# Attention blocks beside a chunk stage: scores and values two blocks at a time, transposes on their own

**Trace summary.** One profiled execution on the slowest core, in us unless ns is written; L12 is line 12 of the kernel. 1 busy time (PEld: TensorE's weight loads), 2 busy tenths in 40 slices (PEclk: granted clock), 3 DMA queues, 4 the chain that ended last, 5 costly groups with the idle time before them and its releaser, 6 DMA issues.

```text
span 700.7 us, 14661 instructions
## 1 busy us (share of the span) xinstructions
PE 693.4 (99%) x5043; PEld 630.1 (90%) x5044; DVE 369.1 (53%) x696; ACT 269.3 (38%) x653; POOL 106.4 (15%) x173
## 2 busy tenths in 40 slices
PE   8999999999999999999999999999999999999997
PEld 6899999999999999999999998888888888888885
DVE  5598547257255626624653578745466544652111
ACT  5546342233243233314322254454455635542121
POOL 7110001000100000010010001222122222212211
PEclk9999999999999999999999999999999999999999
DMA  8972102311401230230017043854456644411110
GB/s 327 342 259 100 45 27 86 118 40 52 138 27 37 101 106 27 72 118 28 24 54 255 16 166 136 286 165 153 145 173 230 208 160 159 155 35 45 33 45 30
DMA packets 29917, 82.76 MB, mean 118 GB/s; under 512 B 3565, under 2 KB 3693, under 8 KB 29872
## 3 DMA queue, kind: packets, MB, share of 16 engines
q1 hardware_dynamic: 24832, 66.66, 28.2%
q0 software_dynamic: 5040, 15.47, 6.4%
HBM read 72.68 MB, written 10.49 MB: 119 GB/s over the span
## 4 chain that ended last, share of the span: by engine, by line
PE 96%; DMA 2%; SPq 1%; issue 0%; POOLq 0%; ACT 0%; ACTq 0%
PE bank L489 29%; PE bank L491 28%; PE bank L490 28%; PE bank L615 3%; PE bank L778 3%; PE bank L591 3%; DMA qk<-in_qk 2%; PE bank L756 1%; PE bank L603 1%; PE bank L738 1%; SPq L403 0%; SPq L390 0%; SPq L399 0%; PE bank L733 0%; POOLq L82 0%
## 5 line engine op out<-in xcount | busy, mean ns | idle before, releaser
L489 PE MATMUL bank<-Wh,abh 128*128 128x272 f32 (+1 forms) x288 | 84.3, 293 | 0.0
L491 PE MATMUL bank<-Wh,abl 128*128 128x272 f32 (+1 forms) x288 | 82.0, 285 | 0.0
L1141 DVE TENSOR_TENSOR wbuf<-raw,wbuf 128x1024 f32 (+1 forms) x64 | 75.3, 1221 | 12.5 <-ACT wbuf L906 12.4
L490 PE MATMUL bank<-Wl,abh 128*128 128x272 f32 (+1 forms) x288 | 81.7, 284 | 0.0
L1340 DVE TENSOR_TENSOR hTl<-bank,hTh 128x512 fp32r<-128x512 f32 x44 | 28.4, 686 | 97.1 <-ACT hTh L954 97.1
L1162 DVE TENSOR_TENSOR ab_f<-bank,a_sb 128x384 f32<-128x384 f32 x48 | 26.8, 558 | 93.6 <-PE bank L491 92.8
L489 PE MATMUL bank<-wbuf,hTh 128*128 (+1 forms) x176 | 70.7, 402 | 0.0
L489 PE MATMUL bank<-wbuf,xsTh 128*128 (+1 forms) x176 | 70.4, 400 | 0.0
L491 PE MATMUL bank<-wbuf,hTl 128*128 (+1 forms) x176 | 68.8, 391 | 0.0
L491 PE MATMUL bank<-wbuf,xsTl 128*128 (+1 forms) x176 | 68.6, 390 | 0.0
L490 PE MATMUL bank<-wbuf,xsTh 128*128 (+1 forms) x176 | 68.6, 390 | 0.0
(11 more groups left out here) (208 smaller groups left out, 1442.1 us busy)
## 6 DMA issues: line engine op xcount, KB each, us to landing
raw<-in_expert_w SPq DMA_DIRECT2D x64, 512.0 KB, 4.4
qk<-in_qk SPq DMA_DIRECT2D x24, 448.0 KB, 4.0
vv<-in_v SPq DMA_DIRECT2D x24, 384.0 KB, 3.1
x_rows<-x_sb POOLq DMA_DIRECT2D x18, 256.0 KB, 2.6
w3r<-in_w3T SPq DMA_DIRECT2D x5, 512.0 KB, 3.6
wo<-in_w_out SPq DMA_DIRECT2D x8, 256.0 KB, 8.3
woT<-in_w_outT SPq DMA_DIRECT2D x4, 512.0 KB, 8.7
w1r<-in_w SPq DMA_DIRECT2D x4, 512.0 KB, 4.6
```

The lines of the kernel that those rows point to most:

```text
L489: pe.matmul(dst, lh, rh, start=first, stop=False)
L490: pe.matmul(dst, lh, rl, start=False, stop=False)
L491: return pe.matmul(dst, ll, rh, start=False, stop=last)
L1141: dve.tensor_tensor(wbuf[:, bass.ds(wcol(e, part, 1, c * PC), PC)], raw[part * NP1 + c][:, :], f32(wbuf[:, bass.ds(wcol(e, part, 0, c * PC ...
```

**Starting point.**

| what | value |
|---|---|
| median of three runs | 703.11 us |
| the profiled execution, its own time | 702.73 us |
| its span in the profile | 700.7 us |
| TensorE busy | 693.4 us, 99% |
| VectorE busy | 369.1 us, 53% |
| ScalarE busy | 269.3 us, 38% |
| GpSimd busy | 106.4 us, 15% |
| chain of waits that ended last | TensorE 96%, DMA 2% |
| granted TensorE clock, mean | 0.998 |
| `score` products in that chain (L591) | 3% |
| `value` products in that chain (L615) | 3% |

**Computes.**

```python
# windowed attention: q, k, v are (4, 8, 576, 64)
scores = scale * q @ k.T                 # query i sees keys i-63 .. i
attn = softmax(where(mask, scores, -1e9))
x = (attn @ v) as 2304 rows of 512
# gated product, 512 -> 1024 -> 1024 -> 512
x = (((x @ w1) * (x @ w2)) @ w3) @ w_out
# one expert of 8 per row
e = argmax(x @ w_gate);  g = softmax(x @ w_gate)[e];  o = sigmoid(x @ w_output_gate)[e]
out = g * o * (relu(x @ ew1[e]) @ ew2[e])
```

**Modification.** It concerns the blocks beside chunk stages (b > 0); the schedule of block 0 in the fold stays. The scores of pieces 0 and 1 are both made at the start of the stage, those of pieces 2 and 3 behind steps 4 and 6. The values of pieces 0 and 1 are both made behind step 6 (just ahead of the scores of piece 3), those of 2 and 3 both inside step 13. The transposes stand behind steps 3, 4, 9 and 11; before, they stood behind 4, 7, 9 and 11, each with `value` or `score` right behind them. Scores of piece 1 go to banks 4 and 6 in place of 5 and 7, and odd pieces use bank 6 for transposes and bank 4 for values. The steps of the other engines and the waits follow. The loads of q and k for a block's last piece move ahead of the loads of v. VectorE's and ScalarE's functions change only in the bank that they read and in the loops over several pieces.

```diff
@@ -268,30 +268,34 @@
             return key_start(3 * j + i) - key_start(3 * j)
 
         head_of_row = lambda G: PLACES[G][2] == 0
-        score_bank = lambda h: bank[5 + 2 * h]
+        score_bank = lambda b, p, h: bank[(4 if b > 0 and p == 1 else 5) + 2 * h]
+        turn_bank = lambda b, p: bank[6 if b > 0 and p % 2 else 4]
+        value_bank = lambda b, p: bank[4 if b > 0 and p % 2 else 6]
         buf_of = lambda p, h: p % 2 * 2 + h
         stats = lambda p: slice(p % 2 * 6, p % 2 * 6 + 6)
 
 
-        def scored(e):
-            return {1: 1, 4: 2, 7: 3}.get(e)
-
-        def laid(e):
-            return {0: 0, 2: 1, 5: 2, 8: 3}.get(e)
-
-        def raised(e):
-            return {1: 0, 3: 1, 6: 2, 9: 3}.get(e)
-
-        def weighed(e):
-            return {2: 0, 4: 1, 7: 2, 10: 3}.get(e)
-
-        def turned(e):
-            return {4: 0, 7: 1, 9: 2, 11: 3}.get(e)
-
-        def valued(e):
-            return {7: 0, 9: 1, 11: 2}.get(e)
-
-        LAST = NP - 1
+        def scored(b, e):
+            return ({4: (2,), 6: (3,)} if b > 0 else {0: (0,), 1: (1,), 4: (2,), 7: (3,)}).get(e, ())
+
+        def laid(b, e):
+            return ({0: (0,), 1: (1,), 5: (2,), 7: (3,)} if b > 0 else {0: (0,), 2: (1,), 5: (2,), 8: (3,)}).get(e, ())
+
+        def raised(b, e):
+            return ({1: (0,), 2: (1,), 6: (2,), 8: (3,)} if b > 0 else {1: (0,), 3: (1,), 6: (2,), 9: (3,)}).get(e, ())
+
+        def weighed(b, e):
+            return ({2: (0,), 3: (1,), 7: (2,), 9: (3,)} if b > 0 else {2: (0,), 4: (1,), 7: (2,), 10: (3,)}).get(e, ())
+
+        def turned(b, e):
+            return ({3: (0,), 4: (1,), 9: (2,), 11: (3,)} if b > 0 else {4: (0,), 7: (1,), 9: (2,), 11: (3,)}).get(e, ())
+
+        def valued(b, e):
+            return ({6: (0, 1)} if b > 0 else {7: (0,), 9: (1,), 11: (2,)}).get(e, ())
+
+        def last_valued(b):
+            return (2, 3) if b > 0 else (3,)
+
 
 
 
...
@@ -456,8 +456,8 @@
             load_v(4)
             load_v(5)
             for G in range(NP, len(PLACES), NP):
-                for load, ahead in ((load_qk, 2), (load_qk, 3), (load_qk, 4), (load_v, 2),
-                                    (load_qk, 5), (load_v, 3), (load_v, 4), (load_v, 5)):
+                for load, ahead in ((load_qk, 2), (load_qk, 3), (load_qk, 4), (load_qk, 5),
+                                    (load_v, 2), (load_v, 3), (load_v, 4), (load_v, 5)):
                     if G + ahead < len(PLACES):
                         load(G + ahead)
 
...
@@ -581,14 +581,16 @@
                 G = b * NP + p
                 j, buf = PLACES[G][2], qk[G % 2]
                 pe.wait_ge(qk_in[G % 2], 16 * (G // 2 + 1))
-                if G > 0:
+                if b == 0 and G > 0:
                     pe.wait_ge(masked, 2 * G)
+                if b > 0 and p != 1:
+                    pe.wait_ge(masked, 2 * (b * NP + (0, 0, 1, 3)[p]))
                 for i in range(3):
                     for h in range(2):
                         rows = slice(h * D, (h + 1) * D)
                         for r in range(2):
                             kc = 2 * QC + r * KC + key_offset(j, i)
-                            mm = pe.matmul(score_bank(h)[r * WIN:(r + 1) * WIN, i * P:(i + 1) * P],
+                            mm = pe.matmul(score_bank(b, p, h)[r * WIN:(r + 1) * WIN, i * P:(i + 1) * P],
                                            buf[rows, r * QC + i * WIN:r * QC + (i + 1) * WIN],
                                            buf[rows, kc:kc + P], start=True, stop=True)
                         if i == 2:
...
@@ -596,34 +598,38 @@
 
             def turn(b, p):
                 G = b * NP + p
-                if G > 0:
+                if b == 0 and G > 0:
                     pe.wait_ge(pt_ok, 2 * G)
+                if b > 0 and p < 2:
+                    pe.wait_ge(masked, 2 * (b * NP + 2))
+                if b > 0 and p >= 2:
+                    pe.wait_ge(o_lo, b * NP + 2)
                 pe.wait_ge(p_ok, G + 1)
                 for i in range(3):
-                    mm = pe.transpose(bank[4][:, i * P:(i + 1) * P], prob[p % 2][:, i * P:(i + 1) * P], ident[:, :])
+                    mm = pe.transpose(turn_bank(b, p)[:, i * P:(i + 1) * P], prob[p % 2][:, i * P:(i + 1) * P], ident[:, :])
                 mm.then_inc(pt_done, 1)
 
             def value(b, p):
                 G = b * NP + p
                 pe.wait_ge(v_in[G % 2], 16 * (G // 2 + 1))
-                pe.wait_ge(pt_ok, 2 * G + 2)
-                if G > 0:
+                pe.wait_ge(pt_ok, 2 * G + 2 if b == 0 else 2 * (b * NP + p // 2 * 2 + 2))
+                if b == 0 and G > 0:
                     pe.wait_ge(o_lo, G)
                 for h in range(2):
                     for i in range(3):
                         for r in range(2):
-                            mm = pe.matmul(bank[6][r * D:(r + 1) * D, (3 * h + i) * WIN:(3 * h + i + 1) * WIN],
+                            mm = pe.matmul(value_bank(b, p)[r * D:(r + 1) * D, (3 * h + i) * WIN:(3 * h + i + 1) * WIN],
                                            vv[G % 2][:, (i * 4 + r * 2 + h) * D:(i * 4 + r * 2 + h + 1) * D],
                                            pT[buf_of(p, h)][:, i * P + r * WIN:i * P + (r + 1) * WIN], start=True, stop=True)
                 mm.then_inc(o_done, 1)
 
-            def attend(b, e, s):
-                if turned(e) is not None:
-                    turn(b, turned(e))
-                if valued(e) is not None:
-                    value(b, valued(e))
-                if s is not None:
-                    score(b, s)
+            def attend(b, e):
+                for p in turned(b, e):
+                    turn(b, p)
+                for p in valued(b, e):
+                    value(b, p)
+                for p in scored(b, e):
+                    score(b, p)
 
             pe.wait_ge(warm_ok, 1)
             warm_up(3)
...
@@ -642,11 +648,12 @@
                         pe.wait_ge(const_ok, 1)
                         G1_turn()
                     if (i, j) == (len(w_order) - 1, 2):
-                        value(0, LAST)
+                        for p in last_valued(0):
+                            value(0, p)
 
                 W_half(it, n, between)
                 if i < len(w_order) - 1:
-                    attend(0, i - 2, fold_scored(i))
+                    attend(0, i - 2)
 
             def chunk(cc, c, b, final):
                 pe.wait_ge(o_lo, (cc + 1) * NP)
...
@@ -691,21 +698,22 @@
 
                 if b is not None:
                     score(b, 0)
+                    score(b, 1)
                 for f in range(KF):
                     hidden_tile(f)
                     if b is not None:
-                        attend(b, f, scored(f))
+                        attend(b, f)
                     if final and f == 1:
                         early_ranks()
                     if final and f == 4:
                         early_ids()
                 for n, tt, i in row_tiles:
                     if b is not None and KF + i == NSTEP - 1:
-                        row_tile(i, n, tt, lambda: value(b, LAST))
+                        row_tile(i, n, tt, lambda: [value(b, p) for p in last_valued(b)])
                     else:
                         row_tile(i, n, tt)
                         if b is not None:
-                            attend(b, KF + i, scored(KF + i))
+                            attend(b, KF + i)
                     if final and i == 1:
                         x_transposes(0, bank[7])
                     if final and i == CT:
...
```

More of the change, by code:

```diff
@@ L329, in build @@
         assert len(w_order) == NSTEP + 2
-        def fold_scored(i):
-            return 0 if i == 2 else scored(i - 2)
         w3_steps = {1: 3, 5: 4, 7: 5, 9: 6, 11: 7}
@@ L841, in value_hi @@
                 act.wait_ge(o_done, b * NP + p + 1)
-                act.activation(pair_x(xTh, b * NP + p), pair_o(bank[6]), ACT.Copy).then_inc(o_hi, 1)
+                act.activation(pair_x(xTh, b * NP + p), pair_o(value_bank(b, p)), ACT.Copy).then_inc(o_hi, 1)
             def hi_w3(it, half=None):
@@ L889, in _ @@
                 if i == len(w_order) - 1:
-                    value_hi(0, LAST)
+                    for p in last_valued(0):
+                        value_hi(0, p)
                 own()
-                if i >= 2 and valued(i - 2) is not None:
-                    value_hi(0, valued(i - 2))
+                for p in valued(0, i - 2):
+                    value_hi(0, p)
                 if i in w3_steps:
@@ L897, in _ @@
                     hi_wo(1, range(3))
-                if raised(i - 2) is not None:
-                    exps(0, raised(i - 2))
+                for p in raised(0, i - 2):
+                    exps(0, p)
                 for part in w12_steps.get(i, ()):
@@ L922, in attend @@
                 def attend(e):
[L923 to L926, removed]
+                    if b is not None:
+                        for p in valued(b, e):
```

(40 more changed lines are left out.)

**Effect.** The edit saved 0.73% of the run time.

The changed kernel took 698.08 us (median of four runs, 697.63 to 698.19) against 703.15 us for the kernel before: a ratio of 0.9927, with a 95% interval of 0.991 to 0.9944. That is 5.07 us less, where 2.0 us had been reckoned. The change made the kernel faster, by two and a half times the sum.

A forecast was written before the change was run, and what follows sets the result against it. TensorE was taken to bound the stretch; per stage 0.30 us less, 0.36 us less and 0.27 us more gave 0.39 us, about 2.0 us over five stages. Forecast 701.2 us, between 700.1 and 702.8.

The forecast's parts named there:

- the sum: Prediction's total for the changed order: 0.39 us less per stage, over five stages about 2.0 us.
- TensorE's own stream bounds the stretch, so only it counts: In the changed stretch TensorE is busy 99% of the span; only shortening or stalling its stream moves the end.
- Exits from partial-array to full products fall from 7 to 4, 0.30 us a stage: Per stage with an attention block, going from half-tile to full products: 0.10 us each, three fewer, 0.30 us less.
- Blocks of 24 keep their own time: Unstated assumption on half-tile score and value blocks: 24 products always take 0.82 or 0.85 us, joined or not.
- Going from transposes to partial-array products costs 0.12 us, and going from transposes to full products 0.09 us: Prices behind transposes: 0.12 us with half-tile products following, 0.09 us with full products following.
- the term of 0.36 less and 0.27 more a stage: Behind transposes: transitions to half-tile fall from 4 to 1, 0.36 us less; exits to full rise 0 to 3, 0.27 more.
- About 1 us of slack before the first transposes, 0.6 us before the next stage: Tighter chains of the other engines: 1/sum multiplication keeps about 1 us, the last two value blocks about 0.6 us.
- The strongest way to the other side: Chain to the first transposes late by about 0.8 us each stage: costs 4 us against 2 gained, ending at 705.1 us.
- The range: Forecast time of the changed kernel: between 700.1 and 702.8 us.

**Why the prediction had the direction right and the size wrong.**

The change took the kernel from 703.15 to 698.08 us, 5.07 us less; 2.0 us had been reckoned. The main cause: every run, an unbroken row of partial-array products of one kind (the 64*64 scores, the 128*64 values), costs 0.36 us (scores) or 0.35 us (values) besides the time of its products, and the change joins blocks so that each of five stages has three runs fewer, one of scores and two of values: 5 x (0.36 + 2 x 0.35) = 5.3 us. The timelines have 5.24 us less over the five stages. Of the 0.36 us, 0.09 is a late first product, 0.11 a late second full product behind the run, and 0.16 lies inside the block (0.15 for values). Scores alone showed it: 8 in a row took 0.38 us, 24 took 0.82, 48 took 1.47. The Trainium skill, page "TensorEngine Tiling (Array Packing)", section "Key Properties", says that a change of the tiling mode, unlike going from tile to tile within it, drains the TensorE. The traces agree in that each change of kind costs time and no such time stands between products of the same kind; that it is a drain which takes the time, no run here shows, and the Trainium skill gives no time for it.

Point by point:

- *TensorE's own stream bounds the stretch, so only it counts.* Right. TensorE stayed busy 99% of the span, and the five stages took 5.24 us less of TensorE's timeline while the span fell by 5.2 us.
- *Exits from partial-array to full products fall from 7 to 4, 0.30 us a stage.* Right: 0.106 us each, 0.32 us.
- *Blocks of 24 keep their own time.* This was left unsaid in the sum, and it is the step that failed: the joins inside an insertion were put at nothing. A block took 0.82 or 0.85 us as the work of 24 products, when 0.16 us of it is paid once for a run. The three joins (scores of pieces 0 and 1, values of 0 and 1, values of 2 and 3) save 0.16, 0.15 and 0.15 us, 0.46 us a stage, more than the whole sum of 0.39. With the scores of two pieces put apart again the kernel took 699.9 us, where blocks that keep their own time would have had 699.1; with every block of scores issued twice the kernel before took 15.2 us more, where they would have had 19.7.
- *Going from transposes to partial-array products costs 0.12 us, and going from transposes to full products 0.09 us.* Both mis-sized, from one slip: the time of eight transposes was taken up to the first full product, 0.79 us, which leaves out the last one's length. At 0.11 us each there is no exit cost, and what is left in front of the block is the entry of 0.09 us that a block behind full products pays as well. So the term of 0.36 less and 0.27 more a stage, 0.09 in all, is 0.27: three entries fewer at 0.09 us. With one group of transposes set apart from the values behind it, the kernel before took 703.2 us against 703.16; by the terms of the prediction it would have taken 0.3 us more. The timelines of the five stages are clearer: 309.38 us against 309.41.
- *The sum.* 0.32 + 0.46 + 0.27 = 1.05 us a stage in place of 0.39. Over five stages that is 5.25 us. The timelines have 5.24, and the medians 5.07; the rest lies within the spread of single runs.
- *About 1 us of slack before the first transposes, 0.6 us before the next stage.* Right. In the stage beginning near 126 us GpSimd ended its multiplication at 143.73 us and the transposes began at 144.76; at that stage's end the last low half of the values was done at 184.97 us and the next scores began at 185.72. No wait of TensorE on another engine shows in the changed stages. (The slack had been read in the stage from 127.67 to 187.91 us of the kernel before. That is the second of the five, with block 2, and not block 1 as was written; the reading stands.) The strongest way to the other side, a chain that comes late and ends at 705.1 us, did not come about. It did in a schedule that paired the transposes: there scores waited 0.75 us for VectorE and the kernel took 701.84 us, against 697.22 with the transposes left apart.
- *The range.* Its low end was 700.1 us. That allowed for the terms read to be somewhat larger, and not for a term never read.

The direction was no luck, since fewer changes of kind is the right mechanism. But the largest term of the gain was not in the sum.

The order of the loads played no part: with it put back the kernel took 698.25 us, and the five stages took the same 304.17 us.

The trace of the kernel before held the answer, though not in the total of an insertion. Transposes, values and scores together lost 2.19 us there, and 0.09 + 0.85 + 0.82 + 0.11 us with the transposes' 0.33 gives 2.20, so blocks that keep their own time fit as well. The starts of the single products inside a block tell them apart. Scores come in fours that start 0.109 us apart, values in fours 0.118 us apart, which gives the marginal prices of 0.027 and 0.029 us. But the second four starts 0.16 us behind the first, 0.05 us late, and whatever follows the block, be it a full product or a product of the other kind, starts 0.11 us late behind scores and 0.10 us late behind values. Together these are the 0.16 and 0.15 us that a run costs inside.

**What to carry to other kernels.**

Count the runs of one array form, not the products or the insertions: between full products each run cost 0.35 to 0.36 us here, for 24 products as for 48, and a change of form inside an insertion still cost 0.15 to 0.16. Before reckoning with the time of a block, ask how it scales: a third and a double of the block give the fixed part, and so do the starts of single products at its two ends; a block's start-to-start time is not its marginal price. When a group's time is divided by its count, take it up to where the stream is steady again, and not to the next product. Joining blocks needs banks and slack for the engines behind; a join that made scores wait 0.75 us for VectorE lost more than it won.

**What the runs showed of the hardware that had not been expected.**

- A run of 64*64 score products costs 0.16 us and 0.0275 us for each product (8: 0.38, 24: 0.82, 48: 1.47 us); the 128*64 value products 0.15 us and 0.029 us each (8: 0.38, 24: 0.85, 48: 1.55 us). The fixed part sits at the run's two ends: 0.05 us behind its first four products and 0.10 to 0.11 us behind its last.
- Going from 128*64 to 64*64 products, both parts of the array, costs the fixed part as well: six changes of kind instead of one took the kernel from 698.1 to 701.89 us. Going on in another bank, or past a semaphore that is already there, costs nothing inside a run: 48 in a row show no gap in their middle.
- Full-array float32 transposes between full products have no fixed part: 0.11 us each, three or six in a row (0.33 and 0.66 us).
